# Attention with a memory, then two feed-forward layers: a sum of phi on GpSimd, the row factors turned with the last phi tile, the last rows' scores and maximum ahead

**Profiler page.** One profiled execution on the slowest core, in us unless ns is written; L12 is line 12 of the kernel. 1 busy time (PEld: TensorE's weight loads), 2 busy tenths in 40 slices (PEclk: granted clock), 3 DMA queues, 4 the chain that ended last, 5 costly groups with the idle time before them and its releaser, 6 DMA issues.

```text
span 1028.9 us, 13936 instructions
## 1 busy us (share of the span) xinstructions
PE 1009.0 (98%) x5184; PEld 818.0 (79%) x5184; DVE 631.5 (61%) x1170; ACT 320.3 (31%) x744; POOL 173.8 (17%) x255
## 2 busy tenths in 40 slices
PE   5999999999999999999999999999999999999998
PEld 2776666778888888888998888888888888888897
DVE  4888888888664444443445566755655655565565
ACT  5999999994322011201212233001000100100000
POOL 5577878771000000000000000000000000000000
PEclk8999999999999999999999999999999999999999
DMA  5343444312330000000000132000000100100010
GB/s 185 125 154 125 135 148 139 119 55 70 107 103 1 1 1 1 0 0 0 1 1 2 61 103 82 21 1 16 26 0 0 41 0 0 41 0 0 0 42 21
DMA packets 22163, 49.50 MB, mean 48 GB/s; under 512 B 5201, under 2 KB 5345, under 8 KB 22113
## 3 DMA queue, kind: packets, MB, share of 16 engines
q1 hardware_dynamic: 21968, 48.84, 14.3%
q10 hardware_dynamic: 144, 0.00, 0.0%
HBM read 44.04 MB, written 4.79 MB: 47 GB/s over the span
## 4 chain that ended last, share of the span: by engine, by line
PE 85%; ACT 7%; DVE 5%; POOL 1%; issue 1%; DMA 0%; POOLq 0%; DVEq 0%; ACTq 0%
PE ps L601 38%; PE ps L615 19%; PE ps L623 19%; ACT prob L747 3%; PE ps L486 3%; DVE x_all L1052 2%; PE ps L525 1%; PE ps L557 1%; ACT x_low L753 1%; PE ps L531 1%; DVE pt_lo L1019 1%; DVE neg_max L1005 1%; PE ps L489 1%; ACT phi_exp L795 1%; DVE x_all L1059 1%
## 5 line engine op out<-in xcount | busy, mean ns | idle before, releaser
L601 PE MATMUL ps<-x_hi,w 128*128 128x512 f32 (+1 forms) x1280 | 362.8, 368 | 0.0
L601 PEld LDWEIGHTS ps<-x_hi,w 128*128 128x128 f32 x1280 | 232.8, 188 | 41.0
L601 PE MATMUL ps<-x_lo,w 128*128 128x512 f32 (+1 forms) x640 | 235.4, 368 | 0.0
L615 PE MATMUL ps<-h_hi,w 128*128 128x512 f32 (+1 forms) x640 | 181.3, 368 | 0.0
L623 PE MATMUL ps<-w,h_hi 128*128 128x512 f32 x576 | 177.7, 390 | 0.0
L601 PEld LDWEIGHTS ps<-x_lo,w 128*128 128x128 f32 x640 | 120.6, 188 | 19.9
L615 PEld LDWEIGHTS ps<-h_hi,w 128*128 128x128 f32 x640 | 116.1, 189 | 19.9
L1096 DVE CAST h_hi<-act_tmp 128x512 fp32r<-128x512 f32 (+1 forms) x160 | 64.0, 400 | 110.4 <-PE ps L615 58.6
L842 ACT ACTIVATE act_tmp<-ps 128x512 f32<-128x512 f32 (+1 forms) x80 | 44.4, 556 | 276.6 <-PE ps L601 276.6
L623 PEld LDWEIGHTS ps<-w,h_hi 128*128 128x128 f32 x576 | 107.2, 188 | 21.6
L615 PE MATMUL ps<-h_lo,w 128*128 128x512 f32 (+1 forms) x320 | 117.7, 368 | 0.0
(11 more groups left out here) (122 smaller groups left out, 1150.4 us busy)
## 6 DMA issues: line engine op xcount, KB each, us to landing
nat<-nat_in SPq DMA_DIRECT2D x16, 768.0 KB, 4.3
qk<-qk_t SPq DMA_DIRECT2D x15, 608.0 KB, 4.6
stage<-w_in SPq DMA_DIRECT2D x32, 256.0 KB, 2.6
stage<-w_out SPq DMA_DIRECT2D x32, 256.0 KB, 3.0
out<-rows_out SPq DMA_DIRECT2D x18, 256.0 KB, 2.1
r_rows<-r_dram SPq DMA_DIRECT2D x32, 128.0 KB, 2.7
r_rows<-r_dram SPq DMA_DIRECT2D x32, 16.0 KB, 2.7
qk<-qk_t SPq DMA_DIRECT2D x1, 352.0 KB, 5.1
```

The lines of the kernel that those rows point to most:

```text
L601: mm = pe.matmul(ps[:, bank:bank + width], w[:, n, wp, 0, cols], xp[:, m, 0:width], start=(m == 0 and part == 0), stop=(m == KM - 1 and pa ...
L615: mm = pe.matmul(ps[:, Y_AT + 512 * m:Y_AT + 512 * m + width], w[:, n, wp, 1, cols], hp[:, n % 2, 0:width], start=(n == 0 and part == 0), ...
```

**Old kernel.**

| | before |
|---|---|
| time, median of 3 (lowest, highest) | 1030.41 us (1030.31, 1030.85) |
| the profiled execution's own time | 1030.66 us |
| its span | 1028.9 us |
| granted TensorE clock, mean | 0.997 |
| busy in the span: TensorE / VectorE / ScalarE / GpSimd | 1009.0 / 631.5 / 320.3 / 173.8 us |
| busy in 168.40 to 182.00 us, about one pair: the same four | 13.35 / 11.78 / 12.48 / 11.43 us |
| ScalarE, positive part of q (line 802), each | 0.737 us |
| GpSimd, sum of phi (line 431), each | 1.560 us |
| GpSimd, wait for line 587 ahead of line 376, 6 times in 100 to 182 us | 15.3 us |

**Reference program.**

```python
B, H, S, D = 4, 8, 576, 64
# q, k, v: B H S D;  M_prev: B H D D;  z_prev: B H D;  beta: H, float32
scores = q @ k.T / sqrt(D), causal
a = softmax(scores)
local = a @ v
phi = lambda x: np.where(x > 0, x, np.exp(x) - 1.0) + 1.0
q_p = phi(q)
mem_out = (q_p @ M_prev) / (q_p @ z_prev + 1e-6)
g = sigmoid(beta)
attn = g * mem_out + (1 - g) * local
x = attn.transpose(0, 2, 1, 3).reshape(B * S, H * D)      # 2304 x 512
h = x @ w_in;   x = elu(h) @ w_out                        # 512 -> 2048 -> 512
h = x @ w_in2;  out = (h * relu6(h + 3) / 6) @ w_out2
```

**Modification.**

- ScalarE no longer computes max(q, 0). GpSimd forms it as q + max(-q, 0) (`phi_line`), from the tile that ScalarE makes for the exponential anyway; that exponential now waits for it, since it overwrites the tile.
- The chunk R is no longer turned by itself. Its transpose goes into the bank of TAIL, just ahead of the last phi tile, and TAIL is turned right behind the scores of tile 0 and ahead of `times_v(2)`. ScalarE copies the factors there, and then PHI and TAIL with one instruction of 576 columns over both banks; VectorE splits them with one. The ring has ten places instead of eleven, and G and Q0 wait for the split of TAIL.
- The scores of tile 4 go ahead of the turning of C00 on TensorE, and their maximum ahead of the first rows' sum on VectorE.
- The DMA queue loads q and k of the next pair ahead of spreading the factors, the natural rows behind it.
- The banks of the last pair's chunks are dealt anew.

```diff
@@ -36,11 +36,11 @@
 G, C00, C01, C10, C11, C2, R, C3, PHI, TAIL = range(10)
 
 Q0 = 10
-RING = (G, Q0, C00, C01, C10, R, C11, C2, C3, PHI, TAIL)
-
-
-LAST_BANKS = {C00: 5, C01: 0, C10: 1, C11: 2, C2: 3, C3: 4, R: 3, PHI: 5, TAIL: 2}
-LAST_BEFORE = {C00: G, C3: Q0, R: C2, PHI: C00, TAIL: C11, Q0: C3}
+RING = (G, Q0, C00, C01, C10, C11, C2, C3, PHI, TAIL)
+
+
+LAST_BANKS = {C00: 4, C01: 0, C10: 1, C11: 2, C2: 3, C3: 5, PHI: 4, TAIL: 5}
+LAST_BEFORE = {C00: G, C3: Q0, PHI: C00, TAIL: C3, Q0: TAIL}
 
 CHUNK = 512
 TAIL_CHUNK = TOKENS % CHUNK
@@ -173,7 +173,7 @@
         if p == PAIRS - 1 and c in LAST_BANKS:
             return 512 * LAST_BANKS[c]
         if p == PAIRS:
-            return 512 * LAST_BANKS[C3]
+            return 512 * LAST_BANKS[PHI]
         return 512 * (4 + (len(RING) * p + RING.index(c)) % 2)
 
 
@@ -320,12 +320,13 @@
                 sp.dma_start(stage[:, n % STAGES, 1, :], w_out[n % KF]).then_inc(w_loaded[n % STAGES], 16)
 
             for g in range(3, PAIRS + 4):
+                if is_pair(g - 1):
+                    load_qk(g - 1)
                 if is_pair(g - 4):
                     spread_r(g - 4)
                 if g in (10, 12, 14):
                     load_weights(STAGES + (g - 10) // 2)
                 if is_pair(g - 1):
-                    load_qk(g - 1)
                     load_nat(g - 1)
                 if 3 <= g < 3 + STAGES:
                     load_weights(g - 3)
@@ -424,6 +425,14 @@
                 ph = phi[:, u].rearrange("p t (a d) -> p (t a) d", a=2)
                 pool.tensor_tensor(ph, ph, f_nat[:, u, :].rearrange("p (x o) -> p x o", o=1).to_broadcast([P, 2 * QT, D]), ALU.mult).then_inc(phi_scaled, 1)
 
+            def phi_line(p):
+                u = p % 2
+                pool.wait_ge(q_negated, p + 1)
+                if p >= 2:
+                    pool.wait_ge(turned[TAIL], p - 1)
+                q = nat[:, u, QT * P:2 * QT * P].rearrange("p (t c) -> p t c", t=QT)
+                pool.tensor_tensor(phi[:, u], q, phi_exp[:, :, :], ALU.add).then_inc(phi_line_done, 1)
+
             def phi_sum(p):
                 u = p % 2
                 pool.wait_ge(phi_line_done, p + 1)
@@ -434,6 +443,7 @@
             pool.tensor_scalar(qk[:, 0, EDGE:QCOLS], qk[:, 0, EDGE:QCOLS], -0.125, 1.0, ALU.mult, ALU.mult).then_inc(first_scaled, 1)
             pool.wait_ge(qk_loaded[0], 16)
             pool.tensor_scalar(qk[:, 0, 0:EDGE], qk[:, 0, 0:EDGE], -0.125, 1.0, ALU.mult, ALU.mult).then_inc(q_scaled, 1)
+            phi_line(0)
             for g in range(1, PAIRS + 2):
                 if is_pair(g - 1) and g >= 2:
                     scale_q(g - 1)
@@ -449,6 +459,8 @@
                     lo_weights((g - 9) // 2, 1)
                 if is_pair(g - 2):
                     phi_by_z(g - 2)
+                if is_pair(g - 1) and g >= 2:
+                    phi_line(g - 1)
                 if is_pair(g - 1):
                     round_vm(g - 1)
                 if is_pair(g - 2):
@@ -503,8 +515,8 @@
                 before, q = RING[at], p if at >= 0 else p - 1
                 if before == Q0 and q >= 1:
                     pe.wait_ge(q0_summed, q)
-                elif before == R and q >= 0:
-                    pe.wait_ge(rounded[R], q + 1)
+                elif before in (PHI, TAIL) and q >= 0:
+                    pe.wait_ge(low_done[TAIL], q + 1)
                 elif before != Q0 and q >= 0:
                     pe.wait_ge(low_done[before], q + 1)
 
@@ -533,14 +545,13 @@
                         pe.wait_ge(end_twice, p + 1)
                         pad = prob[:, u, P_AT[LAST] + EDGE:P_AT[LAST] + KEYS]
                         mm = pe.transpose(ps[:, at + 2 * P:at + 3 * P], pad, ident[:, :])
-                elif c == R:
-                    pe.wait_ge(r_ready, p + 1)
-                    mm = pe.transpose(ps[0:2 * FULL + 1, at:at + P], r_nat[:, u, 0:2 * FULL + 1], ident[:, :])
                 elif c == PHI:
                     pe.wait_ge(phi_scaled, p + 1)
                     for i in range(FULL):
                         mm = pe.transpose(ps[:, at + P * i:at + P * i + P], phi[:, u, i, :], ident[:, :])
                 else:
+                    pe.wait_ge(r_ready, p + 1)
+                    pe.transpose(ps[0:2 * FULL + 1, at + P:at + 2 * P], r_nat[:, u, 0:2 * FULL + 1], ident[:, :])
                     mm = pe.transpose(ps[:, at:at + P], phi[:, u, LAST, :], ident[:, :])
                 mm.then_inc(turned[c], 1)
 
@@ -633,10 +644,11 @@
                 if is_pair(g - 3):
                     times_m(g - 3)
                     first_rows(g - 3)
+                if is_pair(g - 1):
+                    scores(g - 1, 4)
                 if is_pair(g - 2):
                     turn(g - 2, C00)
                 if is_pair(g - 1):
-                    scores(g - 1, 4)
                     scores(g - 1, 3)
                 if is_pair(g - 2):
                     turn(g - 2, C01)
@@ -645,7 +657,6 @@
                     scores(g - 1, 2)
                 if is_pair(g - 2):
                     first_values(g - 2, 0)
-                    turn(g - 2, R)
                     first_values(g - 2, 1)
                     turn(g - 2, C11)
                     turn(g - 2, C2)
@@ -658,8 +669,8 @@
                 if is_pair(g - 1):
                     scores(g - 1, 0)
                 if is_pair(g - 2):
+                    turn(g - 2, TAIL)
                     times_v(g - 2, 2)
-                    turn(g - 2, TAIL)
                     times_v(g - 2, 4)
                     times_v(g - 2, 3)
 
@@ -676,10 +687,9 @@
             turn(last, C3)
             first_values(last, 1)
             times_v(last, 1)
-            turn(last, R)
             turn(last, PHI)
+            turn(last, TAIL)
             times_v(last, 2)
-            turn(last, TAIL)
             pe.wait_ge(low_done[C01], PAIRS)
             hidden(0, 0, 0)
             times_v(last, 3)
@@ -688,12 +698,12 @@
             hidden(0, 1, 0)
             times_m(last)
             first_rows(last)
-            pe.wait_ge(low_done[TAIL], PAIRS)
+            pe.wait_ge(low_done[C11], PAIRS)
             hidden(0, 2, 0)
 
             for n in range(KF):
                 if n == 1:
-                    pe.wait_ge(rounded[R], PAIRS)
+                    pe.wait_ge(low_done[C2], PAIRS)
                 if EARLY <= n + 2 < KF:
                     hidden(0, n + 2, 0)
                 output(0, n, 0)
@@ -758,12 +768,12 @@
                 act.activation(x_low[D:P, :, 0:P], ps[D:P, at:at + 2 * P].rearrange("p (a q) -> p a q", a=2), ACT.Copy).then_inc(q0_low_done, 1)
 
             def round_chunk(p, c):
-                at = ring_at(p, c)
-                act.wait_ge(turned[c], p + 1)
+                at = ring_at(p, PHI if c == TAIL else TAIL if c == R else c)
+                act.wait_ge(turned[TAIL if c == R else c], p + 1)
                 if c == R:
                     if p >= 1:
                         act.wait_ge(r_sent, 16 * p)
-                    act.activation(r_turned[0:2 * FULL + 1, :], ps[0:2 * FULL + 1, at:at + P], ACT.Copy).then_inc(rounded[R], 1)
+                    act.activation(r_turned[0:2 * FULL + 1, :], ps[0:2 * FULL + 1, at + P:at + 2 * P], ACT.Copy).then_inc(rounded[R], 1)
                     return
                 if c == G:
                     if p >= 1:
@@ -779,10 +789,8 @@
                     cp = act.activation(both(pt_hi, t, P * t, EDGE), ps[:, at:at + 2 * (EDGE - P * t)].rearrange("p (a q) -> p a q", a=2), ACT.Copy)
                     if c == C3:
                         cp = act.activation(both(pt_hi, 4, EDGE, S), ps[:, at + 2 * P:at + 3 * P].rearrange("p (a q) -> p a q", a=2), ACT.Copy)
-                elif c == PHI:
-                    cp = act.activation(phi_t_hi[:, 0:EDGE], ps[:, at:at + EDGE], ACT.Copy)
                 else:
-                    cp = act.activation(phi_t_hi[:, EDGE:S], ps[:, at:at + REST], ACT.Copy)
+                    cp = act.activation(phi_t_hi[:, :], ps[:, at:at + S], ACT.Copy)
                 cp.then_inc(rounded[c], 1)
 
 
@@ -794,15 +802,8 @@
                 q = nat[:, u, QT * P:2 * QT * P].rearrange("p (t c) -> p t c", t=QT)
                 act.activation(phi_exp[:, :, :], q, ACT.Relu, scale=-1.0).then_inc(q_negated, 1)
 
-            def positive_q(p):
-                u = p % 2
-                if p >= 2:
-                    act.wait_ge(turned[TAIL], p - 1)
-                q = nat[:, u, QT * P:2 * QT * P].rearrange("p (t c) -> p t c", t=QT)
-                act.activation(phi[:, u], q, ACT.Relu).then_inc(phi_line_done, 1)
-
             def exp_q(p):
-                act.wait_ge(q_negated, p + 1)
+                act.wait_ge(phi_line_done, p + 1)
                 act.activation(phi_exp[:, :, :], phi_exp[:, :, :], ACT.Exp, scale=-1.0).then_inc(phi_exp_done, 1)
 
             def x_round(c, phase):
@@ -857,7 +858,6 @@
             gate_exponents()
             exp_last(0)
             negative_q(0)
-            positive_q(0)
```

(24 more changed lines are left out.)

**Effect.** The kernel needs nearly the same time, 0.29% more.

| | before | changed |
|---|---|---|
| time, median of 9 runs each, on the same chips | 1030.7 us | 1033.47 us (1032.96 to 1034.72) |
| ratio, 95% interval | | 1.0029 (1.0019 to 1.0038) |
| span of the profiled execution | 1028.9 us | 1031.2 us |
| granted TensorE clock, mean | 0.997 | 0.997 |
| one plain pair, in the loop | 13.68 us | 13.90 us |

A forecast was written before the change was run, and what follows sets the result against it. No engine alone was taken as the bound, but a chain over TensorE, ScalarE and VectorE in each attention pair. G's 0.85 us less 0.3 returned gave 0.5 a pair, 7 us over 14 pairs: 1037 us, range 1029 to 1044.

The forecast's parts named there:

- So a pair costs 0.5 us more, and 14 pairs 7 us: Attention pairs: G's delay of 0.85 us less about 0.3 returned makes each pair 0.5 us longer, 14 pairs 7 us.
- The delay of G: Release of phi's bank: phi copied whole after its last tile is turned, split ending at 159.2, moves G by 0.85 us.
- What comes back: Earlier stretch of a pair: taking the factors out of it returns about 0.3 us.
- swapping the last rows' maximum and the first rows' sum keeps the stretch's length: VectorE, ahead of the split of C00: both still stand ahead of it, so no change in length.
- ScalarE's 0.74 us lie beside the path: ScalarE, positive part of q: the 0.74 us removed per pair lies where ScalarE then waits for the maximum.
- the strongest way to faster: ScalarE's load, 12.7 of 13.7 us busy, is the bound: 0.4 us gained per pair, 1025 us; faster had chance 0.17.
- GpSimd has room for 1.6 us: GpSimd, each pair: the addition of about 1.6 us fits the 2.6 us that it waits.
- Start and end change by under 1 us: Kernel outside the 14 pairs: start and end change by under 1 us.

**Why the prediction was right in direction and wrong in size.**

The main cause of the slowdown is the one named: phi's turned tiles are copied and split as one piece, after the last of them has been turned, and only then the bank of the next block (G, the last query tile's probabilities) is free. Putting the copy back into two pieces, the first of them early, with all else of the change in place, took a plain pair (one that rounds no weight tile and meets no wait of its own) from 13.90 to 13.35 us and the kernel from 1.0029 to 0.9975 of the time before. Turning that last tile one step later made a pair 14.53 us long and the kernel 1043.2 us. How the 0.55 us divide between the joining and the later turning was not told apart.

Point by point:

- **"So a pair costs 0.5 us more, and 14 pairs 7 us": the step that failed.** The forecast took 0.85 us of delay for G less 0.3 us that come back. A plain pair costs 0.23 us more (13.90 against 13.68), and the 14 pairs 2.83 us. Both terms of the sum were mis-sized, and both made the pair too long. Besides, six of the 14 pairs, those in which ScalarE also rounds a weight tile, cost only 0.15 us more.
- **The delay of G, forecast as 0.85 us, was 0.63.** The forecast added the full durations of instructions that overlap: 0.39 us for turning the factors and the last tile, 0.27 for the factors' copy, 0.67 for phi's, 0.77 for its split. Measured from the end of the masks, turning takes 0.22 us, since the two transposes start 0.11 us apart and the first starts before the masks are through; the copy of phi begins 0.18 us after the start of the factors' copy, though that one is listed with 0.27 us; it takes 0.62. Some 0.1 us of hand-overs, which the sum left out, make up for part of it: 1.90 us in all, against 1.27 before the change.
- **What comes back, forecast as 0.3 us, was 0.40.** The 0.3 us stood for the factors, which leave the earlier stretch; with phi in two pieces and the kernel else as before, their new place brought 0.21 us. Left out of the forecast was 0.12 us on VectorE; the remaining 0.07 were not told apart. The forecast said that swapping the last rows' maximum and the first rows' sum keeps the stretch's length. From the start of the sums x to that of C00's split VectorE took 2.56 us in the new order and 2.68 in the old one, for the same instructions. With only this swap and the scores of tile 4 moved ahead, the kernel was faster than before, at 0.9973 of its time, and a plain pair took 13.56 us. The two moves were not timed apart.
- **ScalarE's 0.74 us lie beside the path: right.** With GpSimd's addition alone a plain pair kept its 13.68 us, to the hundredth. So the strongest way to faster, that ScalarE's load is the bound, is out; the fastest kernel of this study has the positive part on ScalarE (13.35 us a pair).
- **GpSimd has room for 1.6 us: right, but for the start.** Its wait for TensorE, ahead of rounding M, fell from 15.3 to 7.3 us in six pairs. Only one pair hangs on GpSimd (13.84 us before, 14.18 after). But that part alone cost 1.3 us in the kernel; in the profiled execution 1.5 us of it lay at the start, where the first exponential of q waits for GpSimd, and 0.3 us in that one pair.
- **Start and end change by under 1 us: nearly.** The second pair's scores of tile 0 came 1.09 us earlier, the stretch behind the last pair's was 0.56 us longer, and with phi's copy in two pieces it was not. Together they took another 0.5 us off the total.

Put together: the whole copy costs 0.55 us a pair, the factors' new place brings 0.21, the moves ahead 0.12, and GpSimd's part costs nothing in a plain pair and 1.3 us at the start and in one pair. The kernel that keeps what pays (factors turned with the last tile, moves ahead, natural rows loaded ahead of the weights) and leaves what doesn't (the whole copy, the sum on GpSimd) took 1025.1 us, 0.9948 of the time before (0.9934 to 0.9961).

Left open: what the new order of loads does by itself, why pairs that round a weight tile pay less, and how the start divides between work and clock (below).

**What to carry to other kernels.**

Joining two copies saves an instruction but makes the first buffer wait for the last piece: ask which buffer the joined instruction holds, and who waits for it. When the price of a chain is added up from a trace, take starts and not durations: here four steps priced at 2.1 us by their durations took 1.9, and that, with a gain of 0.1 us on another engine, more than halved the outcome. A change with several parts can hide gains: this one was 0.3% slower as a whole, and two of its three parts, freed of the joined copy and with the natural rows loaded ahead of the weights, made the kernel 0.5% faster.

**What the runs showed of the hardware that was not expected.**

- **Order alone changes VectorE's time.** The sums x, the last rows' maximum and the first rows' sum took 2.56 us in one order and 2.68 in the other. The Trainium skill, "VectorE: DVE Perf Modes", section "Two Vector instructions with no wait between them", says that an instruction starts only when all earlier ones are finished if it begins on other quadrants of partitions than the last access did, and else earlier. By that rule, which the page calls a model, the first half of the first rows' sum (output from partition 0) is held behind the other sum (last output from partition 64), but not behind the maximum (output from partition 0). The trace agrees: it starts 0.09 us before the maximum ends in the new order. The 2.56 us are there in the kernel before with the moves ahead alone, and the 2.68 us in the changed kernel without them. A run that changes the partitions alone was not made.
- **ScalarE's instructions overlap.** In the changed kernel the copy of phi starts at 158.02 us, and the factors' copy ahead of it is listed from 157.84 to 158.11. The Trainium skill, "ScalarE: Activation LUTs", section "What ACT_TABLE_LOAD costs", puts the overlap of instructions back to back at about 93 ns; the trace has 0.09 us, and agrees.
- **A short idle time of TensorE can cost its length twice, but need not.** In the changed kernel with phi in two pieces, where the natural rows came 1.4 us late, TensorE idled for 1.17 us, its granted clock was 0.50 from 187 to 189 us, and the pair took 2.8 us longer. With GpSimd's part taken out of the changed kernel the same thing was seen once: 1.0 us of waiting for the natural rows, TensorE idle for 1.10 us, a clock of 0.50 from 190 to 192 us, and a pair of 15.95 us instead of 13.9. But in the first of these executions an idle time of 0.99 us left the clock at 1.00 and cost the pair 1.3 us. And with the last phi tile turned one step later TensorE idled for 1.02 us ahead of G in every pair, at a granted clock of 1.00 from 40 to 226 us. What decides between the two was not found.
- **The start of the kernel has two courses.** From 14 to 21 us the granted clock was 0.66 in the profiled execution of the kernel before and 0.57 in that of the changed one, but 1.00 in those of the kernel with the moves ahead alone and of the fastest kernel, whose second scores of tile 0 came at 27.0 and 26.8 us, not at 30.2. These two executions are the fastest that were timed of their kernels (of 1025.9 to 1028.2 and 1023.4 to 1025.5 us), so that the course may differ among executions of one kernel. Which part of the change has a share in it was not told apart.
